# Two tiles' products moved ahead of the last half of a matmul group, one more tile turned by DMA, and identity products at the start of a delta-net and MLP kernel

## The chip, the cores and the metric

The kernel runs on one core of one Trainium2 chip. The core has a matrix engine (TensorE, in the views PE, with its weight loads as a row of their own, PEld), a vector engine (VectorE, DVE), a scalar engine (ScalarE, ACT), a general engine (GpSimd, POOL) and a sequencer that issues transfers (SyncE, SP). The five run side by side, each through a list of instructions of its own, and wait for one another by semaphores. The metric is the device time of one execution in microseconds (us); the time of a kernel is the median of its timed executions.

## The reference

Three stages in float32, cut to what matters:

```python
# 1: delta rule, 4 batches x 8 heads, 768 steps, head size 48
for t in range(S):
    y[:, :, t] = einsum('bhd,bhde->bhe', q[:, :, t], state)
    v_old = einsum('bhde,bhd->bhe', state, kt)
    state = state + bt[:, :, :, None] * einsum('bhd,bhe->bhde', kt, vt - v_old)
# 2: x is (3072, 384)
h = (x @ w1) * (x @ w2) @ w3
x = h @ moe_w_out                               # (3072, 384)
# 3: the stage that the change is about
h = x @ w_in                                    # (3072, 1024)
e = exp(h - max(h)); sm = e / (sum(e) + 1e-9)
solu = h * sm
ln = (solu - mean(solu)) / sqrt(var(solu) + 1e-6) * g_ln
out = ln @ w_out                                # (3072, 384)
```

## The kernel before

The attention part works in six groups of 128 steps and fills the gaps of its chain with products of the second stage; m, the product of x @ w1 and x @ w2, is written to DRAM. `w3 @ moe_w_out` is formed at the very start of the program by `w3_wout`, ahead of which stand the first key grams (`key_grams`, k times k) and `WARM` products of an identity matrix with itself.

The third stage follows. `down(n, fs)` makes h2, the input of stage three, for group n (512 tokens) in PSUM banks from m and w3 @ moe_w_out; each float32 operand is split in a high and a low half, so that one product is three passes. `keep_h2(n)` on ACT copies the finished group from PSUM to SBUF (three copies).

Then 24 tiles of 128 tokens, numbered q, pass through this chain:

- PE `hidden(q)`: h = h2 @ w_in, 18 products of 512 columns into one of two pairs of PSUM banks (L629). It waits for the low half of the tile's input, `low_h(q)` on DVE (L508), which waits for the high half, `high_h(q)` on ACT (L384); for tiles from 2 on these two are done inside tile q-2.
- DVE `largest(q)` (L513), ACT `exps(q)` (L392), DVE `centre(q)` (L522 to L527: u = h times e, minus its mean, in SBUF), ACT `squares(q)` (L397), and the small `variance` and `sums` on DVE and `scale` on POOL.
- u must be turned (tokens to columns) for the last product. ACT `split_high` (L405) and POOL `split_low` (L336) part its 32 bits in two planes of 16 bits, SP's `turn_planes` (L312) turns both planes by one DMA, and ACT `merge_high` (L411) and DVE `merge_low` (L548) join them again. ACT `high_ut` (L418) and DVE `low_ut` (L553) then make the high and low halves of the turned u.
- PE `project(q)`: 24 products of 384 columns (L654); ACT `keep_o(q)` (L432) scales the result, and SP sends it out.

PE takes `hidden(q)` and then `project(q - 3)` (`LAG` is 3). The merge of tile q-2 stands inside tile q on ACT and DVE. The order on each engine is that in which the code is written: `tiles` for four tiles at a time, in a loop, with the first and last four written apart. The last two tiles (22 and 23) are not turned by DMA but by PE (`turn_last`, L641), straight from SBUF into PSUM banks, and `high_last` and `low_last` make their halves from there (L423, L560).

At the seam between `down` and the tiles PE does: the first half of `down(5)`, `hidden(0)`, the second half of `down(5)`, `hidden(1)`, `hidden(2)`, `hidden(3)`, `project(0)`, `hidden(4)`, `project(1)`. In the middle of `hidden(1)` it waits until `keep_h2(5)` is done, because the banks of the last group are those into which later products go. On ACT `keep_h2(5)` stands between tile 0 and tile 1.

Of the kernel before, what the change touches and what calls it, by code (L numbers as in the profile page):

```python
# [18 lines left out]
P = 128  # L19
# [8 lines left out]
NT = NG * TPG  # L28
# [89 lines left out]
def mlp_programs(nc, sb, sem, ps, m_dram, w34_dram, win, wo2, gln, out_rows, wst, mfirst, ident, half, gl,  # L118
# [5 lines left out]
    with ExitStack() as mem:  # L124
# [32 lines left out]
        split_last = [(tile_of(mh, 1 + t), tile_of(ml, 1 + t)) for t in range(2)]  # L157
# [35 lines left out]
        tb = [[ps[:, b + j, :] for j in range(2)] for b in (4, 0)]  # L193
# [3 lines left out]
        LAST = NT - 2  # L197
# [66 lines left out]
        def sync(sp):  # L264
# [50 lines left out]
            def tiles(i, last):  # L315
                for r in range(TILES - 2 if last else TILES):
# [11 lines left out]
        def gpsimd(pool):  # L328
# [20 lines left out]
            def tiles(i, last):  # L349
                for r in range(TILES - 2 if last else TILES):  # L350
# [9 lines left out]
        def scalar(act):  # L360
# [59 lines left out]
            def high_last(t):  # L420
                for j in range(2):
                    act.wait_ge(t_done, 2 * t + j + 1)
                    act.copy(split_last[t][0][:, j, :, :],  # L423
                             tb[t][j].rearrange("p (k c) -> p k c", c=P)).then_inc(t_high, 1)
# [8 lines left out]

            def behind(q, i, r):
                if not static_below(q, 2):
                    p = (r - 2) % 2
                    merge_high(q - 2, p, (TILES // 2) * i + r // 2)
                    high_ut(q - 2, p)
# [5 lines left out]
            def tiles(i, last):  # L444
                for r in range(TILES - 2 if last else TILES):
# [3 lines left out]
                    high_h(q + 2, (r + 2) % TILES)  # L449
# [22 lines left out]
            a, b = LAST, LAST + 1  # L472
# [10 lines left out]
            for q in range(b - LAG + 1, NT):  # L483
                keep_o(q, q % TILES, q // 2)

        def vector(dve):
# [69 lines left out]
            def low_last(t):  # L556
                hi, lo = split_last[t]
                for j in range(2):
                    dve.wait_ge(t_high, 2 * t + j + 1)
                    dve.tensor_tensor(lo[:, j, :, :], tb[t][j].rearrange("p (k c) -> p k c", c=P),  # L560
                                      hi[:, j, :, :].bitcast(F32), ALU.subtract).then_inc(t_low, 1)

            def tile(q, i, r):
                largest(q, r % 2)
                if not static_below(q, 2):
                    merge_low(q - 2, r % 2, (TILES // 2) * i + r // 2)
                centre(q, r % 2)
                if not static_below(q, 2):
                    low_ut(q - 2, r % 2)

            def tiles(i, last):
                for r in range(TILES - 2 if last else TILES):
# [5 lines left out]
                    low_h(q + 2, (r + 2) % TILES)  # L578
# [10 lines left out]
            i = NT // TILES - 1  # L589
            a, b = LAST, LAST + 1  # L590
            tile(a, i, 2)
            variance(a - 1, 1)
            sums(a, 2)
            tile(b, i, 3)
            low_last(0)
            variance(a, 2)
            sums(b, 3)
            low_last(1)
            variance(b, 3)

        def tensor(pe):
# [33 lines left out]
            def turn_last(t):  # L635

                pe.wait_ge(centred, LAST + t + 1)
                for j in range(2):
                    for k in range(4):
                        c = (4 * j + k) * P  # L640
                        ins = pe.transpose(tb[t][j][:, k * P:(k + 1) * P], ubuf[:, t, c:c + P], ident[:, :])  # L641
                    ins.then_inc(t_done, 1)

            def project(q, s, parts, ready, step):
# [4 lines left out]
                for j in range(2):  # L649
                    if j == 0 or step:  # L650
                        pe.wait_ge(ready, q + 1 if step == 0 else 2 * (q - LAST) + j + 1)
# [9 lines left out]
            def project_last(t):  # L661
                project(LAST + t, t, split_last[t], t_low, 1)

            def tiles(i, last):
                for r in range(TILES - 2 if last else TILES):
                    q = TILES * i + r
                    if static_below(q, 1):
                        continue
                    hidden(q, r, 0)
                    if static_below(q, 2):  # L670
                        pe.wait_ge(h2_kept, KD * NG)
                    hidden(q, r, 1)
# [8 lines left out]
            for c in range(2):  # L681
                hidden(0, 0, c)
            down(NG - 1, range(KF // 2, KF))
            steps(pe, tiles)
            for q in range(LAST, NT):
                for c in range(2):
                    hidden(q, q % TILES, c)
                project_turned(q - LAG, (q - LAG) % 2)
            for t in range(2):
                turn_last(t)  # L690
            project_turned(LAST - 1, (LAST - 1) % 2)
            for t in range(2):
                project_last(t)
# [4 lines left out]
def attention_programs(nc, sb, sem, ps, m_dram, w34_dram, keys, queries, ktok, vtok, beta, w1, w2, w3t, wo1,  # L698
# [3 lines left out]
    with ExitStack() as mem:  # L702
# [118 lines left out]
        WARM = 6  # L821
# [733 lines left out]
        def tensor(pe):  # L1555
# [210 lines left out]

            pe.wait_ge(consts, 3)
            for _ in range(WARM):
                pe.matmul(ps[:, 3, 0:P], ident[:, :], ident[:, :], start=True, stop=True)
# [79 lines left out]
```

## Time and profile before

| what | us |
|---|---|
| median of 3 timed runs | 698.61 (697.51 to 699.99) |
| the profiled execution, its own time | 695.86 |
| its span, first to last instruction | 694.1 |
| PE busy | 678.7 (98%) |
| DVE, ACT, POOL busy | 440.0 (63%), 392.1 (56%), 213.0 (31%) |
| mean granted clock of TensorE | 0.998 of full |

The span is the stretch from the first to the last instruction of one execution, and 1.76 us of that execution's time lie around it. The profiled execution is 2.75 us below the median of the timed ones; the rows further down are from this execution. PE is the engine that is busy nearly always; what counts are the places where it isn't, or where it is slow.

### The profile page before, as it was taken

The page shows a single profiled execution, that of the slowest core. Times are in us where ns is not written, and L with a number is a line of the kernel's source. Part 1 is how long each engine was busy: PE and PEld are TensorE (multiplying, and loading weights), DVE is VectorE, ACT ScalarE, POOL GpSimd, SP SyncE. Part 2 cuts the span into 40 slices and gives each one's busy share as a digit, 9 for nine tenths or more (in the row PEclk, how much of TensorE's full clock was granted, in tenths as well). Part 3 has the DMA queues.
Part 4 walks back from the last instruction along what each step waited for, and adds up shares of the span by engine and source line. Part 5 has one row for each costly group of instructions (what it writes and reads, how often), then busy time and mean ns, then how long its engine had stood idle before and what let it go on. Part 6 is the DMA issues. An engine that isn't in the chain of part 4 may idle for free.

```text
span 694.1 us, 22162 instructions
## 1 busy us (share of the span) xinstructions
PE 678.7 (98%) x9476; PEld 606.3 (87%) x9476; DVE 440.0 (63%) x659; ACT 392.1 (56%) x650; POOL 213.0 (31%) x224
## 2 busy tenths in 40 slices
PE   6999999999999999999999999999899999999997
PEld 4657899999999999999999888888689999999997
DVE  5969747775793793884112444433587777777772
ACT  4673356357348446543445444443587777777772
POOL 2694312341452351343223100000144333333320
PEclk9999999999999999999999999999999999999999
DMA  8981322432341432341015856600334544444421
GB/s 291 388 266 51 125 85 78 151 106 80 108 131 57 120 117 61 116 154 48 34 48 190 259 179 179 195 8 1 60 73 84 85 94 91 94 89 89 84 54 47
DMA packets 87192, 79.28 MB, mean 114 GB/s; under 512 B 50048, under 2 KB 73728, under 8 KB 87104
## 3 DMA queue, kind: packets, MB, share of 16 engines
q1 hardware_dynamic: 84432, 74.73, 39.0%
q10 hardware_dynamic: 2672, 3.24, 1.3%
q8 instruction: 71, 1.16, 0.7%
q14 instruction: 17, 0.14, 0.1%
HBM read 47.55 MB, written 18.87 MB: 96 GB/s over the span
## 4 chain that ended last, share of the span: by engine, by line
PE 94%; DMA 2%; issue 1%; DVE 1%; ACT 1%; SPq 0%; DVEq 0%; ACTq 0%
PE ps L1694 32%; PE ps L614 14%; PE ps L654 14%; PE ps L629 13%; PE ps L1708 5%; PE ps L1648 3%; PE ps L1619 3%; PE ps L1570 2%; DMA kt<-in_w3t 2%; PE ps L1601 2%; PE ps L1561 2%; PE ps L1661 2%; PE ps L1631 1%; PE ps L1675 1%; ACT e L392 0%
## 5 line engine op out<-in xcount | busy, mean ns | idle before, releaser
L1091 POOL TENSOR_TENSOR msb<-asb 128x256 f32<-128x256 f32 x88 | 76.0, 866 | 202.6 <-ACT asb L1469 197.8
L1469 ACT COPY asb<-ps 128x512 f32<-128x512 f32 x96 | 55.9, 586 | 114.0 <-PE ps L1694 113.5
L336 POOL COPY mrest<-mfirst 128x1024 uint16<-128x1024 uint16 x22 | 42.7, 1943 | 206.4 <-DVE mfirst L527 206.4
L392 ACT ACTIVATE e<-ps,stats 128x1024 f32<-128x1024 f32 x24 | 26.8, 1116 | 52.3 <-DVE stats L513 48.5
L614 PE MATMUL ps<-mh,w34h 128*128 128x512 f32 x144 | 56.0, 389 | 0.0
L614 PE MATMUL ps<-ml,w34h 128*128 128x512 f32 x144 | 56.0, 389 | 0.0
L614 PE MATMUL ps<-mh,w34l 128*128 128x512 f32 x144 | 56.0, 389 | 0.0
L1694 PE MATMUL ps<-xh,w1h 128*128 128x256 f32 x288 | 55.8, 302 | 0.0
L1694 PE MATMUL ps<-xh,w2h 128*128 128x256 f32 x288 | 52.2, 290 | 0.0
L1694 PE MATMUL ps<-xl,w2h 128*128 128x256 f32 x288 | 50.1, 283 | 0.0
L1694 PE MATMUL ps<-xh,w2l 128*128 128x256 f32 x288 | 50.0, 282 | 0.0
L1694 PE MATMUL ps<-xh,w1l 128*128 128x256 f32 x288 | 50.0, 282 | 0.0
L1694 PE MATMUL ps<-xl,w1h 128*128 128x256 f32 x288 | 49.9, 282 | 0.0
L513 DVE TENSOR_REDUCE stats<-ps 128x1 f32<-128x1024 f32 x24 | 29.4, 1224 | 31.6 <-PE ps L629 31.5
L1426 ACT COPY us<-ps 64x768 f32<-64x768 f32 x46 | 36.5, 794 | 15.3 <-PE ps L1619 14.9
L629 PE MATMUL ps<-wih,hh 128*128 128x512 f32 x144 | 41.4, 396 | 2.4 <-DVE hl L508 2.4
L1694 PEld LDWEIGHTS ps<-xh,w1h 128*128 128x128 f32 x288 | 40.5, 190 | 2.8
L1694 PEld LDWEIGHTS ps<-xh,w2h 128*128 128x128 f32 x288 | 41.0, 191 | 1.3
L1694 PEld LDWEIGHTS ps<-xh,w2l 128*128 128x128 f32 x288 | 41.5, 192 | 0.0
L1694 PEld LDWEIGHTS ps<-xl,w2h 128*128 128x128 f32 x288 | 41.4, 192 | 0.0
L629 PE MATMUL ps<-wih,hl 128*128 128x512 f32 x144 | 41.3, 395 | 0.0
L1694 PEld LDWEIGHTS ps<-xh,w1l 128*128 128x128 f32 x288 | 41.3, 191 | 0.0
(184 smaller groups left out, 1663.5 us busy)
## 6 DMA issues: line engine op xcount, KB each, us to landing
m_dram<-msb SPq DMA_DIRECT2D x42, 256.0 KB, 2.4
mrest<-m_dram SPq DMA_DIRECT2D x36, 256.0 KB, 5.8
kt<-in_keys SPq DMA_DIRECT2D x12, 512.0 KB, 4.5
vs<-in_vtok SPq DMA_DIRECT2D x12, 384.0 KB, 3.7
ks<-in_ktok SPq DMA_DIRECT2D x12, 384.0 KB, 4.5
out<-wst SPq DMA_DIRECT2D x48, 96.0 KB, 2.2
z<-in_queries SPq DMA_DIRECT2D x12, 256.0 KB, 4.2
mfirst<-m_dram SPq DMA_DIRECT2D x12, 256.0 KB, 5.5
```

The costliest lines, as they stand in the source:

```text
L336: pool.tensor_copy(planes[:, s, 0, :], ubuf16[:, s, :, 0]).then_inc(l_split, 1)
L392: act.activation(e[:, :], hb[s], ACT.Exp, bias=nmax[:, s:s + 1], accum_out=es[:, s:s + 1]).then_inc(expd, 1)
L513: dve.tensor_reduce(nmax[:, s:s + 1], hb[s], AX_X, ALU.max, negate=True).then_inc(maxed, 1)
L614: ins = pe.matmul(hbank[par][k], w[:, f, k * P:(k + 1) * P], mm[:, u, f % UF, :, :].rearrange("p t c -> p (t c)"), start=(f == 0 and j == ...
L629: ins = pe.matmul(hb[slot % 2][:, c * 512:(c + 1) * 512], xx[:, slot, k, :], w[:, k, c * 512:(c + 1) * 512], start=(j == 0 and k == 0), st ...
L654: ins = pe.matmul(ob[s], xx[:, j, k, :], w[:, 4 * j + k, :], start=(j == 0 and k == 0 and p == 0), stop=(j == 1 and k == 3 and p == 2))
L1091: pool.tensor_tensor(stage(half, f)[:, f % 2, :], asb[:, f % 2, 0:HT], asb[:, f % 2, HT:2 * HT], ALU.mult).then_inc(product, 1)
L1426: ins = act.copy(us[u_rows(bb), :, bb, :], both[u_rows(bb)])
L1469: act.copy(asb[:, f % 2, :], abbank[f % 2]).then_inc(a_kept, 1)
L1619: ins = pe.matmul(chain[g][to, hc(h)], ti[r, par, (NP * tt + g) * H + h, :], right[g][r, hc(h)], start=True, stop=True, tile_position=(r.s ...
L1694: ins = pe.matmul(bank, w[:, k, cols], xx[:, par, k, :], start=(j == 0 and k == 0), stop=(j == 2 and k == KD - 1))
L1708: ins = pe.matmul(w34bank[f % 2], w3s[f][:, c, :], wos[c // 4][:, c % 4, :], start=(c == 0), stop=(c == KF - 1))
```

## The change

Four edits:

1. On PE `hidden(1)` moves ahead of the second half of `down(5)`, next to `hidden(0)`. The wait for `keep_h2(5)` moves from the middle of `hidden(1)` to behind `hidden(2)` (and, met already, behind `hidden(3)`).
2. On ACT and DVE tile 0 is joined (`merge_high`, `high_ut`, `merge_low`, `low_ut`) at the end of tile 1 and no longer inside tile 2, and `keep_h2(5)` goes from behind tile 0 to behind that joining.
3. Tile 22 is turned by DMA like the tiles before it; only tile 23 is left to PE. PE's end becomes `hidden(23)`, `project(20)`, `project(21)`, 8 turning products, `project(22)`, `project(23)`. ACT, DVE, POOL and SP get the planes, the DMA and the joining of tile 22 in place of `high_last(0)` and `low_last(0)`.
4. `WARM` is 7 in place of 6, and a second set of 7 identity products stands behind the first key grams.

The diff, cut to its core:

```diff
-        LAST = NT - 2
+        LAST = NT - 1
...
+            def turned_high(q, s, uses):
+                merge_high(q, s, uses)
+                high_ut(q, s)
...
                     squares(q, r % 2)
-                    if static_below(q, 1):
+                    if static_below(q, 2) and r == 1:
+
+                        turned_high(0, 0, 1)
                         keep_h2(NG - 1, 1)
                         act.wait_ge(h2_kept, KD * NG)
...
-            exps(a, 0)
-            behind(a, i, 2)
-            keep_behind(a, i, 2)
-            squares(a, 0)
-            exps(b, 1)
-            behind(b, i, 3)
-            keep_behind(b, i, 3)
-            high_last(0)
-            squares(b, 1)
-            high_last(1)
+            turned_high(LAST - 2, 1, half_uses - 1)
+            exps(LAST, 1)
+            turned_high(LAST - 1, 0, half_uses)
+            keep_behind(LAST, i, TILES - 1)
+            squares(LAST, 1)
+            high_last()
...
+                    if static_below(q, 2) and r == 1:
+                        merge_low(0, 0, 1)
+                        low_ut(0, 0)
...
+            merge_low(LAST - 2, 1, half_uses - 1)
+            largest(LAST, 1)
+            low_ut(LAST - 2, 1)
+            centre(LAST, 1)
+            variance(LAST - 1, TILES - 2)
+            merge_low(LAST - 1, 0, half_uses)
+            low_ut(LAST - 1, 0)
...
-            for c in range(2):
-                hidden(0, 0, c)
+            for q in range(2):
+                for c in range(2):
+                    hidden(q, q, c)
             down(NG - 1, range(KF // 2, KF))
             steps(pe, tiles)
-            for q in range(LAST, NT):
-                for c in range(2):
-                    hidden(q, q % TILES, c)
-                project_turned(q - LAG, (q - LAG) % 2)
-            for t in range(2):
-                turn_last(t)
-            project_turned(LAST - 1, (LAST - 1) % 2)
-            for t in range(2):
-                project_last(t)
+            for c in range(2):
+                hidden(LAST, TILES - 1, c)
+            project_turned(LAST - 3, 0)
+            project_turned(LAST - 2, 1)
+            turn_last()
+            project_turned(LAST - 1, 0)
+            project_last()
...
+            warm(WARM)
             for tt in range(2):
                 pe.wait_ge(k_first[tt], 16)
                 key_grams(0, tt, first_a[tt])
+            warm(WARM)
```

The order of instructions on PE at the seam. Before, from the second half of `hidden(0)` (L629) to the first rows of the second half of `down(5)` (L614; the six rows of a tile's h are one pass triple for each half of the columns):

```order
L629 MATMUL ps<-wih,hh 128x512 x3
L629 MATMUL ps<-wil,hh 128x512 x3
L629 MATMUL ps<-wih,hl 128x512 x3
L614 MATMUL ps<-mh,w34h 128x512
L614 MATMUL ps<-ml,w34h 128x512
L614 MATMUL ps<-mh,w34l 128x512
```

And in the changed kernel, from the same row on (its lines are 5 higher; `down` is L619):

```order
L634 MATMUL ps<-wih,hh 128x512 x3
L634 MATMUL ps<-wil,hh 128x512 x3
L634 MATMUL ps<-wih,hl 128x512 x3
L634 MATMUL ps<-wih,hh 128x512 x3
L634 MATMUL ps<-wil,hh 128x512 x3
L634 MATMUL ps<-wih,hl 128x512 x3
L634 MATMUL ps<-wih,hh 128x512 x3
L634 MATMUL ps<-wil,hh 128x512 x3
L634 MATMUL ps<-wih,hl 128x512 x3
L619 MATMUL ps<-mh,w34h 128x512
L619 MATMUL ps<-ml,w34h 128x512
L619 MATMUL ps<-mh,w34l 128x512
```

The 18 products of tile 1 have come ahead of the 36 of the half group.

The order on ACT at the same place. Before, from the squares of tile 0 (the first L397) to the exponentials of tile 2 (the last L392), with `keep_h2(5)` as L380 and the joining of tile 0 still to come:

```order
L397 ACTIVATE junk,stats<-mfirst 128x1024
L380 COPY h<-ps 128x512 x3
L392 ACTIVATE e,stats<-ps,stats 128x1024
L384 CAST hh<-h 128x384
L405 COPY mrest<-mfirst 128x1024
L397 ACTIVATE junk,stats<-mfirst 128x1024
L392 ACTIVATE e,stats<-ps,stats 128x1024
```

And now, over the same stretch:

```order
L397 ACTIVATE junk,stats<-mfirst 128x1024
L392 ACTIVATE e,stats<-ps,stats 128x1024
L384 CAST hh<-h 128x384
L405 COPY mrest<-mfirst 128x1024
L397 ACTIVATE junk,stats<-mfirst 128x1024
L411 COPY mrest<-mrest 128x1024
L418 CAST uth<-mrest 128x1024
L380 COPY h<-ps 128x512 x3
L392 ACTIVATE e,stats<-ps,stats 128x1024
```

`keep_h2(5)` now stands behind the whole of tile 1 and behind the joining of tile 0 (L411, L418).

The end of ACT's program. Before, from the last exponentials but one (tile 22) on:

```order
L392 ACTIVATE e,stats<-ps,stats 128x1024
L411 COPY mrest<-mrest 128x1024
L418 CAST uth<-mrest 128x1024
L432 ACTIVATE wst<-ps,stats 128x384
L397 ACTIVATE junk,stats<-mfirst 128x1024
L392 ACTIVATE e,stats<-ps,stats 128x1024
L411 COPY mrest<-mrest 128x1024
L418 CAST mh<-mrest 128x1024
L432 ACTIVATE wst<-ps,stats 128x384
L423 CAST mh<-ps 128x512 x2
L397 ACTIVATE junk,stats<-mfirst 128x1024
L423 CAST mh<-ps 128x512 x2
```

And now, from behind the joining of tile 20 on (the first row is the new plane of tile 22):

```order
L405 COPY mrest<-mfirst 128x1024
L432 ACTIVATE wst<-ps,stats 128x384
L397 ACTIVATE junk,stats<-mfirst 128x1024
L411 COPY mrest<-mrest 128x1024
L418 CAST mh<-mrest 128x1024
L392 ACTIVATE e,stats<-ps,stats 128x1024
L411 COPY mrest<-mrest 128x1024
L418 CAST uth<-mrest 128x1024
L432 ACTIVATE wst<-ps,stats 128x384
L397 ACTIVATE junk,stats<-mfirst 128x1024
L423 CAST mh<-ps 128x512 x2
L432 ACTIVATE wst<-ps,stats 128x384 x3
```

The joining of tile 21 has come ahead of the exponentials of tile 23, and that of tile 22 is new behind them.

## Rows read from the trace of the kernel before

**Rows 1.** The page: busy time of TensorE, its share of the span, instructions.

```profile
PE 678.7 (98%) x9476; PEld 606.3 (87%) x9476; DVE 440.0 (63%) x659; ACT 392.1 (56%) x650; POOL 213.0 (31%) x224
```

**Rows 2.** Timeline of PE at the seam: start us, us, instruction.

```profile
495.52 0.84 PE L629 MATMUL ps<-wih,hl 128*128 128x512 f32 x3
498.75 0.98 PE L629 MATMUL ps<-wih,hh 128*128 128x512 f32 x3 [2.38 <-DVE hl L508]
...
504.70 0.44 PE L654 MATMUL ps<-woh,uth 128*128 128x384 f32 x1
...
508.96 0.86 PE L629 MATMUL ps<-wih,hh 128*128 128x512 f32 x3
```

**Rows 3.** Windows: stretch, length, busy times, then the granted clock (PEclk).

```profile
500.00:502.00 2.00, 2.00 (x6) 1.59 (x5) 1.38 (x2) 2.00 (x3) 0.00 (x0) 0.50 1.16 213
```

**Rows 4.** Chain that ended last, in order of time: start us, us, what.

```profile
642.03 4.12 PE ps L629 x18
646.15 4.18 PE ps L654 x24
...
677.32 12.75 PE ps L654 x72
```

**Rows 5.** Timeline of ACT at the seam.

```profile
486.79 0.18 ACT L397 ACTIVATION_READ_ACCUMULATOR junk<-mfirst 128x1 f32 x1
488.24 1.56 ACT L380 COPY h<-ps 128x512 f32<-128x512 f32 x3 [1.26 <-PE ps L614]
493.63 1.12 ACT L392 ACTIVATE e<-ps,stats 128x1024 f32<-128x1024 f32 x1 [3.82 <-issue]
...
499.02 0.19 ACT L397 ACTIVATION_READ_ACCUMULATOR junk<-mfirst 128x1 f32 x1
...
500.96 1.34 ACT L411 COPY mrest<-mrest 128x1024 uint16<-128x1024 uint16 x1
502.33 1.05 ACT L418 CAST uth<-mrest 128x1024 fp32r<-128x1024 f32 x1
```

**Rows 6.** Timeline of DVE at the seam.

```profile
484.96 0.54 DVE L508 TENSOR_TENSOR hl<-h,hh 128x384 fp32r<-128x384 f32 x1
...
497.62 1.07 DVE L508 TENSOR_TENSOR hl<-h,hh 128x384 fp32r<-128x384 f32 x1
498.61 1.21 DVE L513 TENSOR_REDUCE stats<-ps 128x1 f32<-128x1024 f32 x1
...
510.70 1.23 DVE L553 TENSOR_TENSOR ml<-mrest,mh 128x1024 fp32r<-128x1024 f32 x1
```

**Rows 7.** Line L312, the turning DMAs: the first one's issue; all 22, issue to landing.

```profile
486.57 2.14 SPq L312 DMA_TRANSPOSE mrest<-mrest  x1
...
DMA to landing us min/median/max: 4.2/4.3/6.0
```

**Rows 8.** Line L641, turning by PE: min, median, max ns, first and last start us.

```profile
L641 PE MATMUL ps<-ident,mfirst x16: 270/273/273, 675.1 to 676.7; 128*128 128x128 f32 x16
```

**Rows 9.** Timelines of the last tiles: ACT (tile 21), then DVE (tiles 22, 23).

```profile
659.62 1.04 ACT L405 COPY mrest<-mfirst 128x1024 uint16<-128x1024 uint16 x1
...
662.00 0.19 ACT L397 ACTIVATION_READ_ACCUMULATOR junk<-mfirst 128x1 f32 x1
...
666.76 0.75 DVE L527 TENSOR_SCALAR mfirst<-mfirst,stats 128x1024 f32<-128x1024 f32 x1
...
671.11 1.23 DVE L513 TENSOR_REDUCE stats<-ps 128x1 f32<-128x1024 f32 x1 [1.59 <-PE ps L629]
```

**Rows 10.** Timeline of PE at the start (a float32 product shows as two records).

```profile
1.74 2.93 PE L1769 MATMUL ps<-ident 128*128 128x128 f32 x12 [1.74 <-POOL ident L1029]
...
9.16 2.85 PE L1708 MATMUL ps<-vs,kt 128*128 128x384 f32 x8 [2.00 <-DMA kt<-in_w3t]
12.84 2.85 PE L1708 MATMUL ps<-mfirst,kt 128*128 128x384 f32 x8 [0.83 <-DMA mfirst<-in_wo]
16.20 2.85 PE L1708 MATMUL ps<-vs,kt 128*128 128x384 f32 x8 [0.51 <-DMA kt<-in_w3t]
```

More of the change, by code:

```diff
@@ L156, in mlp_programs @@
         split = [(uth, utl), (tile_of(mh, 0), tile_of(ml, 0))]
-        split_last = [(tile_of(mh, 1 + t), tile_of(ml, 1 + t)) for t in range(2)]
+        split_last = tile_of(mh, 1), tile_of(ml, 1)
         osb = wst[:, :, :, :].rearrange("p a k c -> p a (k c)")
@@ L192, in mlp_programs @@
         hb = [ps[:, b:b + 2, :].rearrange("p b c -> p (b c)") for b in (0, 6)]
[L193 removed]
+        tb = [ps[:, 4 + j, :] for j in range(2)]
         ob = [ps[:, 2 + j, 0:DM] for j in range(2)]
         LAG = 3
[L197 removed]
+        LAST = NT - 1
         ALL_W = KF + NU * (NG - 2)
@@ L315, in tiles @@
             def tiles(i, last):
-                for r in range(TILES - 2 if last else TILES):
+                for r in range(TILES - 1 if last else TILES):
                     q = TILES * i + r
@@ L349, in tiles @@
             def tiles(i, last):
-                for r in range(TILES - 2 if last else TILES):
+                for r in range(TILES - 1 if last else TILES):
                     q = TILES * i + r
@@ L444, in tiles @@
             def tiles(i, last):
-                for r in range(TILES - 2 if last else TILES):
+                for r in range(TILES - 1 if last else TILES):
                     q = TILES * i + r
@@ L448, in tiles @@
                     behind(q, i, r)
-                    high_h(q + 2, (r + 2) % TILES)
+                    if not (last and r + 2 >= TILES):
+                        high_h(q + 2, (r + 2) % TILES)
                     split_high(q, r % 2, (TILES // 2) * i + r // 2)
@@ L564, in tile @@
                 largest(q, r % 2)
-                if not static_below(q, 2):
+                if not static_below(q, 3):
                     merge_low(q - 2, r % 2, (TILES // 2) * i + r // 2)
                 centre(q, r % 2)
-                if not static_below(q, 2):
+                if not static_below(q, 3):
                     low_ut(q - 2, r % 2)
             def tiles(i, last):
-                for r in range(TILES - 2 if last else TILES):
+                for r in range(TILES - 1 if last else TILES):
                     q = TILES * i + r
@@ L577, in tiles @@
                     sums(q, r)
-                    low_h(q + 2, (r + 2) % TILES)
+                    if not (last and r + 2 >= TILES):
+                        low_h(q + 2, (r + 2) % TILES)
+                    if static_below(q, 2) and r == 1:
+                        merge_low(0, 0, 1)
+                        low_ut(0, 0)
             for n in range(1, NG):
@@ L588, in vector @@
             steps(dve, tiles)
[L589 to L599, printed above, removed]
+            half_uses = NT // 2
+            merge_low(LAST - 2, 1, half_uses - 1)
[5 more added lines that the diff above has]
+            low_ut(LAST - 1, 0)
+            sums(LAST, TILES - 1)
+            low_last()
+            variance(LAST, TILES - 1)
         def tensor(pe):
@@ L659, in project_turned, with project_last @@
                 project(q, s, split[s], ut_low, 0)
-            def project_last(t):
-                project(LAST + t, t, split_last[t], t_low, 1)
+            def project_last():
+                project(LAST, 1, split_last, t_low, 1)
             def tiles(i, last):
-                for r in range(TILES - 2 if last else TILES):
+                for r in range(TILES - 1 if last else TILES):
                     q = TILES * i + r
-                    if static_below(q, 1):
+                    if static_below(q, 2):
                         continue
-                    hidden(q, r, 0)
-                    if static_below(q, 2):
+                    for c in range(2):
+                        hidden(q, r, c)
+                    if static_below(q, LAG + 1):
                         pe.wait_ge(h2_kept, KD * NG)
-                    hidden(q, r, 1)
                     if not static_below(q, LAG):
@@ L1765, in group, with warm @@
                     fill(tt, 7)
+            def warm(count):
+                for _ in range(count):
+                    pe.matmul(ps[:, 3, 0:P], ident[:, :], ident[:, :], start=True, stop=True)
             pe.wait_ge(consts, 3)
-            for _ in range(WARM):
-                pe.matmul(ps[:, 3, 0:P], ident[:, :], ident[:, :], start=True, stop=True)
+            warm(WARM)
             for tt in range(2):
```

37 lines of the change are left out of this document (18 added, 19 removed).

## Prediction

> **What bounds the kernel now.** I read the page first: TensorE is busy for 678.7 of 694.1 us [rows 1], so time can only be won where it stands still or runs slowly, or where it does work that can be left out. Then its timeline at the two seams that the change touches, and last what the other engines do there.
>
> At the seam from the group products to the tiles, the last three products of tile 2's h start at 495.52 and the next would start at 496.20 (a triple takes 4.12 / 6 = 0.69, [rows 2, 4]). Tile 3's h starts at 498.75 instead, after 2.38 us of waiting for the low half of its input. Then it is slow as well: it takes from 498.75 to 504.70, 5.95 us, where an undisturbed one takes 4.12; the granted clock between 500 and 502 is 0.50, the lower of TensorE's two levels, 1.2 instead of 2.4 GHz [rows 2, 3, 4]. The first projection takes 4.26, to 508.96, where 4.18 is usual. Had nothing been late, tile 4's h would have started at 496.20 + 4.12 + 4.18 = 504.50; it starts at 508.96. So 4.46 us lie here, about half as waiting and half as the slow clock behind it.
>
> Why is the low half late? On DVE it stands behind tile 1's whole centring, and comes 497.62 - 493.63 = 3.99 us after tile 1's exponentials start on ACT [rows 5, 6]. Those could not start before tile 1's h was there, and that came after the whole second half of the group. In the meantime DVE and ACT were done with tile 0.
>
> At the end, project(20) is over at 675.1; then come 16 turning products, a wait, and three projections, which take 12.75 from 677.32, so PE ends at 690.07 [rows 4, 8].
>
> **The seam, edits 1 and 2.** PE's work is the same, in another order. The h of tile 1 ended at 492.1 (496.20 less 4.1 for tile 2); now the half group's 36 products, 8.2 us at 0.69 for three, come behind it, and it ends at 483.9. DVE is busy with tile 0 until 484.96 + 0.54 = 485.50, then takes the maximum of tile 1 (1.21, to 486.7); ACT is free at 486.79 + 0.18 = 486.97 [rows 5, 6]. So the exponentials of tile 1 start at 487.0, not 493.63, and tile 3's low half, 3.99 later plus its own 1.07, is there at 492.1. PE wants it at 496.20. That wait goes, with 4 us to spare.
>
> What is late next is the wait for keep_h2(5), which now stands ahead of tile 3's h on PE. On ACT the work from the start of tile 1's exponentials to the end of its squares took 499.02 + 0.19 - 493.63 = 5.58, so it ends at 492.57. Behind it now stand the joining of tile 0, 502.33 - 500.96 = 1.37 and 1.05, and then the three copies, 1.56: 496.55 [rows 5]. The turned planes of tile 0 are there: issued at 486.57, they land at 490.9, at most (6.0) at 492.6 [rows 7]. So PE, ready at 496.20, goes on at about 496.6: a stall of 0.4. It cannot be much less than 0, nor more than about 1, by these durations; I take 0.4.
>
> Does so short a stall bring the clock down? In this trace waits of 0.83 and 0.51 at the start left the products behind them at 2.85 each, as long as those before, while 2.38 was followed by the lower level [rows 2, 3, 10]; 0.4 lies near the former. I take no fall, and as the other end 1.83 + 0.08 = 1.9 for one, as it was here. The Trainium skill (TensorE: Matmul & The Clock Gate, "A second HAM failure mode: psum-queue depth-cycling") tells of a kernel in which frequent tiny pauses between groups of products kept the clock going up and down. By that rule the 0.4 us would be a danger and the gain at the seam 2.1; the rows of 0.83 and 0.51 do not bear it out.
>
> From there: tile 3's h ends at 500.7, the first projection at 504.9, tile 4's h at 509.0. The first projection's low half is there at 494.99 + 1.23 = 496.2. The second one's needs a look: it ended at 510.70 + 1.23 = 511.93, 13.32 us after the maximum of tile 2 had started [rows 6]. That maximum now starts at 496.4, and one low half of 1.23 (tile 0's) has gone out of the stretch: 508.5, half a microsecond in time. With nothing taken off it would be 509.7, 0.7 late, once; bound 0 to 0.7, taken as 0. Gain at the seam: 4.46 - 0.4 = 4.05.
>
> **The end, edit 3.** PE loses 8 of 16 turning products, each (676.7 - 675.1) / 15 = 0.107 us [rows 8], and the wait ahead of project(21), which now follows project(20) at once. So: 675.1 + 4.18 = 679.28, eight turnings to 680.14, two projections to 688.50, and 0.21 for start and tail (12.75 - 3 x 4.18): 688.7, against 690.07. Gain 1.4, if nothing is late.
>
> The others: u of tile 22 is centred at 666.76 + 0.75 = 667.51. ACT then makes its plane, keeps an output and squares, 2.57 us as for tile 21 (659.62 to 662.19): 670.1; joins tile 21, 1.37 and 1.05: 672.5; DVE's low half of 21 is there at 673.8, wanted at 675.1 [rows 5, 6, 9]. The maximum of tile 23 ends at 672.34, so its exponentials start at 672.5 as well, and DVE is through with the centring and small sums at the latest 3.99 later, 676.5. The new DMA of tile 22 is issued some 2 to 3 us after 667.51 (tile 0's went out 1.6 after row 484.96) and takes 4.3 to 6.0: landed at 674 to 676.5, so hidden. Then DVE joins tile 22 (no more than ACT's 1.37: 677.9), ACT casts (678.9), DVE subtracts (680.1). Wanted at 680.14. By the upper bounds it is just in time; bound of the stall 0 to 0.5, taken as 0. POOL gets one more plane and SP one DMA ahead of two outputs, both before tile 23 wants them; the halves of tile 23 have all of project(22) as cover.
>
> **The start, edit 4.** The first set grows by two records of 2.93 / 12 = 0.24, 0.5 in all; the second set's 14 records take 1.5 at 0.107 or 3.4 at 0.24. They go into a stretch in which PE waits: 2.00 for w3 up to 9.16, then 0.83, then 0.51 until 16.20, from where on it works through [rows 10]. At the worst the products of 9.16 start at 7.16 + 0.5 + 3.4 = 11.1, and two sets of 2.68 end at 16.4: 0.2 late. At the best nothing is felt. I take 0. If the loads that cover this came sooner, it would cost up to 3.4.
>
> Can it gain? The Trainium skill (same page, "Part 1: The HAM clock gate") says that the slow level is the default and activity releases it. The first identity products agree with that, 0.24 each against 0.107 at the end. But the products at 9.16 and 16.20 took the same 2.85, so the clock did not fall in between here, and by the rows the second set gives nothing; by the rule it might in executions that wait longer.
>
> **Sum.** 4.05 + 1.4 + 0 = 5.45. The profiled execution took 695.86, so its like would take 690.4, with a span of 688.65. The median stands 2.75 above that execution; I keep this distance: 698.61 - 5.45 = 693.2.
>
> **Rivals.**
> 1. *The short stall still brings the clock down.* Price 1.9, 695.1. Against it: the waits at the start; for it: those stood among other work. 0.12.
> 2. *ACT and DVE are late at the end.* Tile 22's chain is just in time by upper bounds; if the DMA or the joining came 1.4 us later, edit 3 would give nothing: 694.6. 0.10.
> 3. *The identity products help.* If in the timed executions, which are longer, the clock fell in the wait before 9.16, a fall costs up to the 1.9 seen at the seam, of which the waits of 0.83 and 0.51 hide 1.34 at least in part. With 0.6 to 1.9 more: 691.3 to 692.6. 0.10.
> 4. *Slower.* keep_h2(5) now stands behind a DMA: if tile 0's planes land later than 492.6, each microsecond is one of stall for tile 3's h, and past 2 us the clock falls too. To eat up 5.45 and 2.1 more, after 1.9 for the clock, takes a landing 5.7 us too late, 11.7 after issue; the longest of 22 is 6.0. Then 700.7. 0.04.
> 5. *No net change.* The wait at the seam only moves to DVE, which would have to be 4 to 5 us later than worked out; or the scatter of the runs hides it: near 698. 0.05.
>
> **Numbers.** Forecast 0.59 (692.4 to 694.2), rivals 0.41 together. A measurement can tell about 0.3% from no change, 2.1 us, so faster means below 696.5: the forecast, rivals 1 to 3, together 0.91, less 0.04 for two prices at once: 0.87. Same 0.08 and slower 0.05 take these up beside rivals 5 and 4. The range goes from rival 3 with the scatter of the medians (690.8) to rivals 1 and 2 with some of theirs (695.9).
>
> **What would show it.** Right: PE has no wait for the low half of h, a wait of 0 to 1 us for keep_h2 in front of tile 3's h, clock 1.00 through the seam, tile 4's h 4 us sooner; 8 turning products, no wait ahead of the last three projections; the first products of w3 no later than 16.2 for the third set. Wrong: a clock of 0.50 anywhere near the seam, a wait for the joined tiles at the second or the last but one projection, or PE working without a gap from 7 to 16 us and past it.

## The result and the profile after

The changed kernel's median is 689.5 us (four runs: 689.36, 689.41, 689.58, 693.6) against 698.76 for the kernel before on the same chip: a ratio of 0.988 [0.984, 0.992], 9.3 us faster. The forecast was 693.2, its range 690.8 to 695.9; the time lies below it. The profiled execution took 689.36 with a span of 687.6, where that of before took 695.86 with 694.1: 6.5 us between the two profiles, 9.3 between the medians. The study is about the 2.8 that lie between these differences.

The page of the changed kernel, TensorE's row [rows 1]:

```profile
PE 677.4 (99%) x9484; PEld 606.0 (88%) x9484; DVE 443.6 (65%) x659; ACT 394.7 (57%) x651; POOL 215.5 (31%) x225
```

Its view of waits for PE (line waited on, releaser: total us, times, longest):

```profile
PE ps L1773 <- POOL ident L1033: 1.7, 1, 1.7
PE ps L1635 <- issue: 1.2, 1, 1.2
...
PE ps L1712 <- DMA mfirst<-in_wo: 0.5, 1, 0.5
PE ps L1712 <- DMA kt<-in_w3t: 0.2, 1, 0.2
```

The 2.38 us for the low half [rows 2] are gone, and nothing of the third stage stands in the list. What is left are the start, loads, and gaps called "issue", in which PE waited for nothing that the profile shows.

**The seam.** PE's timeline (start us, us, instruction); the first row is the last triple of tile 2's h, the second the first of tile 3's, then come the first projection and tile 4's h [rows 2]:

```profile
494.81 0.84 PE L634 MATMUL ps<-wih,hl 128*128 128x512 f32 x3
495.57 0.96 PE L634 MATMUL ps<-wih,hh 128*128 128x512 f32 x3
...
499.80 0.33 PE L659 MATMUL ps<-woh,uth 128*128 128x384 f32 x1
...
503.99 0.86 PE L634 MATMUL ps<-wih,hh 128*128 128x512 f32 x3
```

The granted clock over the stretch in which it was 0.50 before [rows 3] is the third number from the end:

```profile
498.00:504.00 6.00, 6.00 (x34) 5.69 (x33) 5.53 (x11) 3.44 (x7) 2.06 (x3) 1.00 0.16 31
```

A triple takes 0.68, so tile 3's h would have started at 495.49 and starts at 495.57: a stall of 0.08. From tile 0's h to tile 4's it is 475.09 to 503.99, 28.90 us; before it was 475.80 to 508.96, 33.16. The seam gave 4.26 (what held PE there before, e4 shows below).

ACT and DVE there [rows 5, 6], and tile 22's new chain (its DMA's issue on SP, its joining on ACT, its low half on DVE), from the timeline:

```profile
486.17 1.10 ACT L392 ACTIVATE e<-ps,stats 128x1024 f32<-128x1024 f32 x1
490.14 1.07 DVE L509 TENSOR_TENSOR hl<-h,hh 128x384 fp32r<-128x384 f32 x1
493.01 1.05 ACT L418 CAST uth<-mrest 128x1024 fp32r<-128x1024 f32 x1
493.96 1.55 ACT L380 COPY h<-ps 128x512 f32<-128x512 f32 x3
506.82 1.23 DVE L554 TENSOR_TENSOR ml<-mrest,mh 128x1024 fp32r<-128x1024 f32 x1
...
665.12 1.92 SPq L312 DMA_TRANSPOSE mrest<-mrest  x1
669.40 1.37 ACT L411 COPY mrest<-mrest 128x1024 uint16<-128x1024 uint16 x1 [0.71 <-DMA mrest<-mrest]
673.14 1.23 DVE L554 TENSOR_TENSOR utl<-mrest,uth 128x1024 fp32r<-128x1024 f32 x1 [1.16 <-ACT uth L418]
```

**The end.** The chain that ended last (start us, us, what) [rows 4]: two projections, eight turnings, two projections, without a wait.

```profile
666.19 8.35 PE ps L659 x48
674.55 0.88 PE ps L646 x8
675.42 8.34 PE ps L659 x48
```

In the timeline project(21) starts at 670.22, as project(20) ends; from there to the end of PE at 683.76 it is 13.54 us. Before it was 675.1 to 690.07, 14.97. So the end gave 1.43 on PE. Tile 22's low half is there at 673.14 + 1.23 = 674.4, and project(22), which wants it, starts in the timeline at 675.18:

```profile
675.18 0.42 PE L659 MATMUL ps<-woh,uth 128*128 128x384 f32 x1
```

**The start.** PE's timeline: the second identity set, the first three w3 sets [rows 10], and a product group of the attention part (`cross_half`) at 45 us:

```profile
7.40 1.83 PE L1773 MATMUL ps<-ident 128*128 128x128 f32 x14
9.47 2.85 PE L1712 MATMUL ps<-vs,kt 128*128 128x384 f32 x8 [0.24 <-DMA kt<-in_w3t]
12.78 2.85 PE L1712 MATMUL ps<-mfirst,kt 128*128 128x384 f32 x8 [0.45 <-DMA mfirst<-in_wo]
15.60 2.85 PE L1712 MATMUL ps<-vs,kt 128*128 128x384 f32 x8
...
45.54 0.88 PE L1635 MATMUL ps<-us,a 32*32 32x48 f32 x64
```

In the kernel before this last group had a gap that the prediction had not looked at:

```profile
46.13 0.75 PE L1631 MATMUL ps<-us,a 32*32 32x48 f32 x51
47.66 0.36 PE L1631 MATMUL ps<-us,a 32*32 32x48 f32 x13 [0.78 <-issue]
```

Both kernels have one more gap of this kind, in the second `cross_half`: before, then the changed kernel:

```profile
70.70 0.71 PE L1631 MATMUL ps<-us,a 32*32 32x48 f32 x48
72.96 0.37 PE L1631 MATMUL ps<-us,a 32*32 32x48 f32 x16 [1.54 <-issue]
...
70.16 0.54 PE L1635 MATMUL ps<-us,a 32*32 32x48 f32 x32
71.86 0.54 PE L1635 MATMUL ps<-us,a 32*32 32x48 f32 x32 [1.17 <-issue]
```

Tile 0's h starts 0.71 sooner after the change. With 4.26 at the seam and 1.43 at the end that makes 6.4 of the 6.5 between the two profiles. By the profiles of the experiments the part ahead of the third stage is the one that differs from execution to execution.

### The profile page after: what moved, and what is told of

It reads as the page before. It is cut to its first block, busy times and chain, and to the rows that moved or that the text cites. A ratio compares the mean times of both kernels' runs of the same rounds, so it can differ in the third digit from the quotient of the medians.

```text
span 687.6 us, 22191 instructions
## 1 busy us (share of the span) xinstructions
PE 677.4 (99%) x9484; PEld 606.0 (88%) x9484; DVE 443.6 (65%) x659; ACT 394.7 (57%) x651; POOL 215.5 (31%) x225
## 3 DMA queue, kind: packets, MB, share of 16 engines
q8 instruction: 71, 1.16, 0.7%
## 4 chain that ended last, share of the span: by engine, by line
PE 97%; DMA 1%; issue 1%; SPq 0%; ACT 0%
PE ps L1698 32%; PE ps L659 15%; PE ps L634 14%; PE ps L619 14%; PE ps L1712 6%; PE ps L1652 4%; PE ps L1623 3%; PE ps L1574 2%; PE ps L1605 2%; PE ps L1565 2%; PE ps L1665 2%; DMA mfirst<-in_wo 1%; PE ps L1635 1%; PE ps L1679 1%; PE ps L646 0%
## 5 line engine op out<-in xcount | busy, mean ns | idle before, releaser
L619 PE MATMUL ps<-mh,w34h 128*128 128x512 f32 x144 | 56.0, 389 | 0.0
L619 PE MATMUL ps<-ml,w34h 128*128 128x512 f32 x144 | 56.0, 389 | 0.0
L619 PE MATMUL ps<-mh,w34l 128*128 128x512 f32 x144 | 56.0, 389 | 0.0
L392 ACT ACTIVATE e<-ps,stats 128x1024 f32<-128x1024 f32 x24 | 26.8, 1116 | 44.4 <-DVE stats L514 43.0
L1698 PEld LDWEIGHTS ps<-xh,w2l 128*128 128x128 f32 x288 | 41.5, 192 | 0.0
L1698 PEld LDWEIGHTS ps<-xl,w1h 128*128 128x128 f32 x288 | 41.1, 190 | 0.0
L523 DVE SCALAR_TENSOR_TENSOR mfirst<-ps,e 128x1024 f32<-128x1024 f32 x24 | 29.4, 1225 | 18.2 <-ACT e L392 18.2
```

The lines of the kernel that those rows point to most:

```text
L523: dve.scalar_tensor_tensor(out=ubuf[:, s, :], in0=hb[s], scalar=1.0, in1=e[:, :], op0=ALU.mult, op1=ALU.mult, accum_out=us[:, s:s + 1]).th ...
L619: ins = pe.matmul(hbank[par][k], w[:, f, k * P:(k + 1) * P], mm[:, u, f % UF, :, :].rearrange("p t c -> p (t c)"), start=(f == 0 and j == ...
L1698: ins = pe.matmul(bank, w[:, k, cols], xx[:, par, k, :], start=(j == 0 and k == 0), stop=(j == 2 and k == KD - 1))
```

## The experiments

### Each edit by itself

**e1_no_ident**: the changed kernel without edit 4.

```diff
-        WARM = 7
+        WARM = 6
...
                 key_grams(0, tt, first_a[tt])
-            warm(WARM)
```

> The changed kernel without edit 4 (6 identity products, no second set). Theory A, the identity products take away a loss at the start that most timed runs of before have and its profiled one has not (698.76 against 695.86, while the changed kernel's timed runs lie at its profiled 689.4): the median is 692 to 693 and the clock of most runs is under 0.999. Theory B, the seam and the end give more in the timed runs than in the profiled one: 689.9 to 690.2 (0.6 for the start of the third set of w3 products, 16.20 against 15.60 in the two profiles). Theory C, the timed runs of before lose time elsewhere or at random: scattered from 690 to 693.

Measured 693.96 (11 runs, 690.75 to 698.56), ratio to before 0.993 [0.990, 0.996]. Its profiled execution took 698.39. PE's timeline at the place just shown, and the windows view behind it:

```profile
45.47 0.75 PE L1635 MATMUL ps<-us,a 32*32 32x48 f32 x51
51.25 0.53 PE L1635 MATMUL ps<-us,a 32*32 32x48 f32 x13 [5.03 <-issue]
```

```profile
50.00:54.00 4.00, 2.75 (x17) 1.51 (x16) 2.07 (x3) 0.00 (x0) 3.62 (x4) 0.50 0.07 23
```

The gap of 0.78 stands at the same product (the 52nd of 64) and lasts 5.03 us here; behind it the granted clock is 0.50. So edit 4 is worth 2.5 to 4.5 us in the median (693.96 against 691.44 in e5, below, and 689.5), and what it takes away is not at the start but at 45 us and behind: PE reaches this group at 45.47 here and at 45.54 in the changed kernel.

**e2_ident_alone**: the kernel before with edit 4 only (`WARM` 7, and the second set behind the first key grams).

```diff
-        WARM = 6
+        WARM = 7
...
                 key_grams(0, tt, first_a[tt])
+            for _ in range(WARM):
+                pe.matmul(ps[:, 3, 0:P], ident[:, :], ident[:, :], start=True, stop=True)
```

> The kernel before with edit 4 alone. Theory A: 3 us under before, 695 to 696, with clocks of 0.998 as in the profiled execution of before (the fall behind the seam's wait stays). Theory B: 0.6 under before, 698. Theory C: anything from 695 to 699, scattered.

Measured 696.86 (12 runs), ratio 0.997 [0.994, 1.000]: 2.2 us in the medians. No gap at 45 us in its profile; the wait and the slow clock at the seam are there as before.

**e3_seam_alone**: the kernel before with edits 1 and 2 only.

```diff
-            for c in range(2):
-                hidden(0, 0, c)
+            for q in range(2):
+                for c in range(2):
+                    hidden(q, q, c)
...
+                    if static_below(q, 2) and r == 1:
+                        turned_high(0, 0, 1)
                         keep_h2(NG - 1, 1)
```

> The kernel before with edits 1 and 2 alone. By the two profiled executions the seam is worth 4.3: tile 4's h starts 33.16 us after tile 0's before and 28.89 after. Theory A: 694.5 (the loss at the start stays). Theory B: 691.5, since the seam then holds the 2.9 as well. Theory C: between, scattered.

Measured 694.7 (9 runs), ratio 0.993 [0.989, 0.996]: 4.4 us in the medians. The clock is 1.00 from 498 to 504. The gap in the first cross_half is 1.33. Of the three theories A comes nearest in the medians (e1 693.96, e2 696.86, e3 694.7, each within 2 us of it); B, which had 691.5 here, is out; the scatter within each kernel is C's.

**e4_end_alone**: the kernel before with edit 3 only.

```diff
-        LAST = NT - 2
+        LAST = NT - 1
```

> The kernel before with edit 3 alone. By the two profiled executions the end is worth 1.4 (from the end of project(20): 14.97 before, 13.54 after). All theories: 697.2 to 697.5; if it gives 2 or more, a part of the unexplained gain lies at the end.

Measured 696.78 (12 runs), ratio 0.998 [0.995, 1.001]: 2.3 us, not told from nothing by its interval; the third stage of its profile gives 1.5 (table below). Its profiled execution took 702.59, although it is the same program as before up to the third stage. The timeline of PE says why:

```profile
47.15 0.75 PE L1629 MATMUL ps<-us,a 32*32 32x48 f32 x51
52.45 0.54 PE L1629 MATMUL ps<-us,a 32*32 32x48 f32 x13 [4.54 <-issue]
```

The same gap at the same product, 4.54 us. So the gap belongs to the kernel before, in some executions short and in others long, and the profiled one of before had been a lucky one.

This profile also shows what held PE at the seam. Its order there is that of before, and tile 3's h waits 2.38 us as before, but the clock stays at 1.00 behind that wait. PE's timeline (tile 3's h, then the first projection) and the windows view:

```profile
507.08 0.96 PE L629 MATMUL ps<-wih,hh 128*128 128x512 f32 x3 [2.38 <-DVE hl L507]
...
513.04 0.45 PE L654 MATMUL ps<-woh,uth 128*128 128x384 f32 x1 [1.58 <-DVE utl L552]
```

```profile
510.00:512.00 2.00, 1.46 (x7) 0.88 (x5) 1.82 (x5) 1.97 (x3) 0.16 (x1) 1.00 0.25 46
```

Tile 3's h is done sooner, and PE then waits 1.58 us for the low half of tile 0's turned u. From tile 0's h to the first projection it is 484.14 to 513.04, 28.90 us; before, with the slow clock, it is 475.80 to 504.70, also 28.90. So in the kernel before the slow clock at the seam cost nothing measurable: behind it stood the joining of tile 0, which edit 2 moves.

### What the gap is

The page lists a queue "q8 instruction" with 71 packets and 1.16 MB, 16.3 KB each: I take it for PE's own program, fetched while it runs. (PE has 9484 products and as many weight loads in the changed kernel, some 267 of both for each packet.) The DMA view over a narrow window shows when one packet goes (queue, kind: packets, MB, share of 16 engines). In the changed kernel, over 39.3 to 40.7 us:

```profile
q1 hardware_dynamic: 107, 0.39, 69.3%
q10 hardware_dynamic: 100, 0.15, 29.7%
q8 instruction: 1, 0.02, 5.2%
```

In the one without edit 4, over 48.7 to 50.2; between 42.5 and 48.8 this queue has none:

```profile
q10 hardware_dynamic: 111, 0.15, 28.3%
q1 hardware_dynamic: 59, 0.14, 26.0%
q8 instruction: 1, 0.02, 4.8%
```

In narrower windows this packet starts at 48.87, and PE goes on at 51.25. In the changed kernel the packet had started at 39.42, 6 us ahead of its use. The other two queues fill the engines in this stretch; that the packet waits among the data is likely, but no view shows when it was asked for.

That gave theory F: PE stands still because the next 16 KB of its program are late, and edit 4, whatever its products do, puts 32 more instructions (16 products, each with its weight load) ahead, so that the border at which the next block is asked for is passed sooner, ahead of a wait in the fifth w3_wout instead of behind it. (PE's timeline shows no such wait: in before it runs without a gap through the fifth w3_wout, from 36.48 to 41.74.) The Trainium skill (Runtime: NRT & Kernel Launch, "Instruction fetch mechanics") says that an engine's program comes in blocks of 16 KiB, 256 instructions, through a queue of its own, and that the cost of a border is mostly hidden. The size agrees with the 16.3 KB here; that it is hidden does not, with 0.78 to 5.09 us at one border. The count agrees as well: between the two gaps of before lie 507 products and 506 weight loads, 1013, where four blocks hold 1024; semaphore instructions are not in that count. Rival W (K in the expectations of e5 to e8): the identity products help as such, by keeping TensorE's clock or filling its wait.

**e5_changed_again**: the changed kernel, unaltered, beside the next runs.

> The changed kernel, unaltered, beside the three below and with more runs. Theory F (PE's own program comes in blocks through the same 16 DMA engines as the data; in the kernels without edit 4 a block is asked for so late in the start's full DMA stretch that PE stands still inside cross_half of the first group, 0.8 to 5.0 us in the four profiles; edit 4 puts the block's border ahead of a run of long w3 products): median 689.5 to 691.5, no gap at the 601st record of PE. Theory K (the identity products keep the clock up): the same.

Measured 691.44, ratio 0.990 [0.986, 0.994]; six runs in two clusters, 688.67 to 689.23 and 693.65 to 694.12. The profiled one is of the first. So the changed kernel too has longer executions; the first four runs had caught one in four.

**e6_pad_early**: e1 with 32 semaphore increments on PE where edit 4 has its second set, and no product.

```diff
+        pad = sem("pad")
...
                 key_grams(0, tt, first_a[tt])
+            for _ in range(32):
+                pe.sem_inc(pad, 1)
```

> e1_no_ident with 32 semaphore increments on PE behind the first key grams, where edit 4 has its second set: no products, PE stands as idle as in e1, but the code behind has as many more instructions ahead of it as edit 4 gives (8 products, each 2 weight loads and 2 passes). Theory F: as the changed kernel, 690 to 692, no gap of over 0.3 inside cross_half of the first tiles. Theory K: as e1_no_ident, 694, with that gap.

Measured 693.34 (7 runs, 691.48 to 695.37), ratio 0.992 [0.989, 0.995]. The gap at 45 us is gone, but the increments have a price of their own, on PE's timeline:

```profile
11.92 4.51 PE L1713 MATMUL ps<-vs,kt 128*128 128x384 f32 x8 [4.61 <-issue]
```

4.61 us for 32, 0.14 each, so the first w3 products start 2.4 later than in the changed kernel, and these eight take 4.51, not 2.85. The time lies between what the two theories had; that the price of the increments ate up F's gain is a reading.

**e7_before_pad**: the same 32 increments in the kernel before.

> The kernel before with the same 32 increments and nothing else. Theory F: 2 to 3 us under before, as e2_ident_alone (696.9 against 699.1). Theory K: as before.

Measured 697.18 (12 runs), ratio 0.997 [0.994, 1.000]. That is 1.6 us under before, less than F's 2 to 3. No gap in the first cross_half; w3 again late, at 12.74. What is new is the scatter: 695.75 to 698.78, where before, run beside it, has 696.11 to 703.56 (18 runs). The long executions of before are gone, without any product.

**e8_pad_late**: e1 with the 32 increments behind the fifth w3_wout, hence behind the place at which F puts the border.

```diff
             w3_wout(4, range(KF))
+            for _ in range(32):
+                pe.sem_inc(pad, 1)
```

> e1_no_ident with the 32 increments behind the fifth w3_wout, so past the block's border and ahead of the place where PE stands still. Same instructions as e6_pad_early. Theory F: as e1_no_ident, 693 to 695, since the block is asked for no earlier, and the gap lies 16 records sooner in the code. Theory K: as e1_no_ident too. If it were as fast as e6, the number of instructions would matter and not where the border falls, and F would be wrong.

Measured 690.51 (6 runs, 688.91 to 693.98), ratio 0.988 [0.985, 0.992]. This is a miss for F as I had put it: the group runs without a gap, and by the expectation's own words the number of instructions matters then, not where the border falls.

```profile
46.57 0.89 PE L1636 MATMUL ps<-us,a 32*32 32x48 f32 x64
```

The packet goes at 41.71, 7 us sooner than in e1. The gap in the second cross_half, which every profile here has, is the longest here, 2.08 at 73 us, with a clock of 0.50 behind it.

**e9_pad_mid**: e1 with the 32 increments behind the third w3_wout, where PE has products in store, so that they cost nothing and the border lies where edit 4 puts it.

```diff
             w3_wout(2, range(KF))
+            for _ in range(32):
+                pe.sem_inc(pad, 1)
```

> The changed kernel without edit 4, and with 32 semaphore increments on TensorE behind the third w3_wout, where its products run without a wait. They put the same number of instructions ahead of the later ones as edit 4 does, and no product. Theory F (TensorE's program comes in blocks of 16 KB through the full transfer engines, and edit 4 moves the border at which the next block is asked for ahead of the wait in the fifth w3_wout): as with edit 4, 690 to 691.5, instruction packet at 38 to 40 us, no gap inside cross_half near 45 to 51, clock 1.00 there. Theory W (the identity products themselves help, by warming TensorE or by filling its wait at the start): as without edit 4, 693 to 695, and a gap inside cross_half of 0.8 to 5.

Measured 690.35 (6 runs, 689.02 to 694.39), ratio 0.987 [0.983, 0.991]: no different from the changed kernel, with no identity product. PE's timeline at its first w3 products and at 46 us:

```profile
9.39 4.81 PE L1713 MATMUL ps<-vs,kt 128*128 128x384 f32 x8 [0.74 <-DMA kt<-in_w3t]
...
46.45 0.88 PE L1636 MATMUL ps<-us,a 32*32 32x48 f32 x64
```

The packet goes at 39.92. So W falls, and of F the number of instructions holds. The first w3 products run at about half rate here (4.81 for eight, 2.85 in the changed kernel), yet tile 0's h starts at 475.68, only 0.6 later. That the identity products would prevent this half rate is not shown: of the ten profiles without the second set, six have 4.5 to 5.5 for these eight products and four (before, e1, e3, e11) have 2.85.

**e10_pad_late_again** and **e11_no_ident_again**: e8 and e1, each executed once more, with its profile.

> The kernel with the 32 increments behind the fifth w3_wout once more, one look. If its lack of a gap in the first cross_half was luck of the transfer queue, a gap of 0.5 to 5 appears this time in the first or second cross_half and the time is 690 to 696; if the place of the increments matters, the first cross_half is without a gap again and the packet starts near 42.

> The changed kernel without edit 4 once more, one look. Theory F: a gap in the first cross_half again (any of 0.7 to 5), its packet started after 44, 691 to 698. Theory W: no need of a gap there, but the first w3 products at half rate or the clock low somewhere ahead of 45.

e10 took 693.21: again no gap in the first cross_half, its packet at 41.47, a gap of 1.80 in the second. So e8 was hardly luck; the increments work behind the supposed border too, which F does not explain. e11 took 697.0: again a gap at the same product, 5.09, the packet at 48.49, the clock at 0.50 behind it.

**e12_changed_look**: the changed kernel, unaltered, executed once, with its profile.

> The changed kernel unaltered, one look, to see in a profile what the executions near 693.8 have that those near 689 lack. Theory F: a gap of 1 to 4 at another border of TensorE's program (in the second cross_half or later), with or without a stretch of clock 0.5 behind it. Rival: a fall of the clock at the seam from down to the tiles, behind the stall for keep_h2. If it comes out near 689, nothing is learnt.

It took 691.27, 1.9 us more than the profiled execution of the result, and shows what such an execution has. PE's timeline, then the windows view:

```profile
46.48 0.58 PE L1635 MATMUL ps<-us,a 32*32 32x48 f32 x35
48.91 0.53 PE L1635 MATMUL ps<-us,a 32*32 32x48 f32 x29 [1.84 <-issue]
```

```profile
50.00:52.00 2.00, 2.00 (x18) 0.62 (x20) 1.90 (x5) 0.00 (x0) 2.00 (x3) 0.50 0.28 97
```

The gap is back, at the first cross_half, where the expectation had another border; its packet goes at 46.00. It stands behind 35 of the 64 products, no longer behind 51: 16 products sooner, just the 16 that edit 4 put ahead. A wait for data would stand at the same product; this one stands at the same count of instructions. The second cross_half says the same in all 14 profiles: its gap stands behind 48 of 64 products in the five without edit 4 or increments, behind 32 in the nine others, with the increments alone too. So edit 4 does not remove the border; with it the block is mostly there in time. The executions near 693.8 were not caught.

### All profiled executions side by side

The packets fit the gaps. In the six profiles with a gap in the first cross_half, PE goes on 2.4 to 2.9 us after this packet starts: 45.04 and 47.66 in before, 46.11 and 48.84 in e3, 50.00 and 52.45 in e4, 48.87 and 51.25 in e1, 48.49 and 51.03 in e11, 46.00 and 48.91 in e12. In the eight without a gap the packet starts 2.6 us (e7) to 7.0 us (e5) ahead of the group. In the second cross_half PE goes on 2.2 to 2.5 us after its packet starts, in all 14.

Tile 0's h is the first instruction of the third stage. Its start and the rest of the span behind it, from each profile:

| kernel | gap in first cross_half | tile 0's h starts | from there to the end |
|---|---|---|---|
| before | 0.78 | 475.80 | 218.3 |
| e3, seam alone | 1.33 | 477.93 | 214.1 |
| e4, end alone | 4.54 | 484.14 | 216.8 |
| e1, e11, without edit 4 | 5.03, 5.09 | 484.12, 482.72 | 212.6, 212.6 |
| changed: result, e5, e12 | none, none, 1.84 | 475.09, 474.94, 477.02 | 212.5, 212.6, 212.6 |
| e2, edit 4 alone | none | 476.24 | 218.3 |
| e9, increments in the middle | none | 475.68 | 212.5 |
| e8, e10, increments late | none, none | 478.62, 478.96 | 212.6, 212.5 |
| e6, e7, increments early | none, none | 477.27, 478.53 | 212.5, 218.3 |

The last column depends on edits 1 to 3 alone, to 0.1 us: 4.2 for the seam, 1.5 for the end, 5.8 for both. In these profiles the whole scatter lies ahead of the third stage. The five executions without edit 4 or increments reach tile 0's h at 480.9 in the mean, the four with edit 4 at 475.8.

## Why the prediction was wrong

The step that failed is the term for edit 4, "I take 0", and with it the distance to the median that was kept; the terms for the seam and the end came out.

- **The seam, 4.05.** Right: 4.2 to 4.3. "I take 0.4" for the stall was too much, 0.08 measured: the copies of keep_h2(5) end at 495.51, where the forecast, less the 0.71 that the start gave, had 495.84. I added whole durations of rows; in the trace a row on ACT often starts 0.1 ahead of the end of the one before it. No clock fall, as forecast. But "about half as waiting and half as the slow clock" misread the loss before: e4 loses the same with the clock at 1.00, since PE then waits 1.58 for the joining of tile 0. The sum came out because edit 2 moves that joining too. Nor does a wait "past 2 us" always bring the clock down: the same 2.38 did in before and did not in e4. The rule of the Trainium skill weighed there (TensorE: Matmul & The Clock Gate, "A second HAM failure mode: psum-queue depth-cycling") was not put to the test by 0.08 us.
- **The second projection's low half**, forecast 0 to 0.7 late: there at 506.82 + 1.23 = 508.05, just ahead of the projection's first product at 508.11:

```profile
508.11 0.44 PE L659 MATMUL ps<-woh,mh 128*128 128x384 f32 x1
```

- **The end, 1.4.** Right: 1.4 to 1.5, no wait; tile 22 had 0.8 us in hand, where "just in time" was the forecast by the upper bounds.
- **"I take 0" for edit 4, and "I keep this distance"** from the profiled execution to the median: here the prediction failed. Edit 4 measured 2.2 to 4.5 us. With it PE stands still in the first cross_half in one of four profiles (1.84), without it and without increments in all five (0.78 to 5.09), for a late block of its program. I compared the loads that hide the identity products and looked no further than 16 us. The page's instruction queue and the "issue" gap at 47 us, both in the trace of before, were left unread. By the profiles of the same start (0.78, 1.33, 4.54, 5.03 and 5.09 us for that gap) the 2.75 us between the profiled execution and the median seem to be for the most part a loss that changes from execution to execution, and I carried it over as if it belonged to every kernel. The third stage gives 5.8; the medians' 9.3 leave 3.5 for the start. By e2 and e1 edit 4 gives 2.2 (696.86 against 699.07) to 4.5. Sizes from single edits: 4.4 + 2.3 + 2.2 = 8.9 of 9.3, the 2.3 within its interval of nothing. In e5 the whole change gave 7.3 (691.44 against 698.74), so the 9.3 of the first four runs is at the high end.
- **Rival 3**, that the identity products help in executions that wait longer, had the sign and the executions right, at 0.10, and the mechanism wrong: it put the loss at the wait before 9.16 us and in the clock there. e9 gets the same time with those products at half rate and no identity product added.
- Rivals 1, 2, 4 and 5 did not come about.

Shown: the gaps stand at a fixed count of instructions, PE goes on 2.2 to 2.9 us after a packet of the instruction queue starts, and shifting the count without any product takes the gap away from the first cross_half (e6 to e10). Only argued: that the packet waits among the data, and that a wait in the fifth w3_wout decides when the block is asked for. PE's timeline has no wait there, and e8 and e10 speak against that form of it too, since their increments stand behind the border as I had placed it and still had the packet sent at 41.5. What sets the moment of the request stays open, and so do the executions of the changed kernel near 693.8.

## What to carry to other kernels

Before costing a change, ask why the profiled execution differs from the median, and look for the reason also in the part that the change moves by its mere count of instructions; a gap that waits for nothing, in a stretch in which the DMA engines are full, is a candidate for a late block of the engine's own program. When the clock falls behind a wait, ask what PE would have waited for next at full clock. A cheap test is to shift the program by a few instructions that do nothing, at a place where the engine has work in store. Sum durations along an engine by the starts of rows, not by their lengths.

## What the runs showed of the hardware

- A late packet of 16.3 KB of the instruction queue, taken for PE's program, costs 0.78 to 5.09 us at one border, and 0.62 to 2.08 at the one in the second cross_half, which every kernel here still has in its profile; PE goes on 2.2 to 2.9 us after the packet starts.
- Gaps of 0.78, 1.33, 1.54 (before, at 73 us) and 1.79 (e9, at 73) left the granted clock at 1.00; gaps of 1.80 (e10), 1.82 (e1, at 79 us), 1.84 (e12), 2.08 (e8) and 4.5 to 5.1 were followed by 0.50, for some 3 us and more. The wait of 2.38 at the seam was followed by 0.50 in before, e2 and e7 and by 1.00 in e4, so the length of a single wait does not decide it.
- A semaphore increment on PE took 0.13 to 0.14 us where nothing hid it (32 in 4.22 us in e7, in 4.61 in e6).
